# Logits of nine of twelve tiles move from TensorE to VectorE, and the choice of the first two slots is made one expert later

**Profiler page.** One profiled execution on the slowest core, in us unless ns is written; L12 is line 12 of the kernel. 1 busy time (PEld: TensorE's weight loads), 2 busy tenths in 40 slices (PEclk: granted clock), 3 DMA queues, 4 the chain that ended last, 5 costly groups with the idle time before them and its releaser, 6 DMA issues. The chain is left out here.

```text
span 866.3 us, 12983 instructions
## 1 busy us (share of the span) xinstructions
PE 835.8 (96%) x4635; PEld 748.8 (86%) x4635; DVE 481.0 (56%) x943; ACT 423.4 (49%) x805; POOL 213.8 (25%) x260
## 2 busy tenths in 40 slices
PE   5699999999999999999999999999999999999996
PEld 4689999898989999898989899898998778888884
DVE  2785675652357564325556433744645775798452
ACT  4685664642346363434546333242435454687451
POOL 7884532511143141214132100100000222111210
PEclk9899999999999999999999999999999999999999
DMA  4542443431144352204333220255610398994410
GB/s 162 201 146 77 143 160 122 161 117 51 57 138 138 119 182 78 93 25 149 106 135 117 103 85 25 86 167 210 226 42 37 128 380 303 391 331 144 141 36 26
DMA packets 50141, 119.93 MB, mean 138 GB/s; under 512 B 5047, under 2 KB 5063, under 8 KB 50064
## 3 DMA queue, kind: packets, MB, share of 16 engines
q1 hardware_dynamic: 45760, 108.44, 35.8%
q0 software_dynamic: 2576, 7.39, 2.5%
q10 hardware_dynamic: 1728, 3.15, 0.9%
HBM read 112.67 MB, written 7.08 MB: 138 GB/s over the span
## 5 line engine op out<-in xcount | busy, mean ns | idle before, releaser
L1537 PE MATMUL bank<-xTh,w1h 128*128 128x384 f32 (+2 forms) x544 | 181.1, 333 | 3.7 <-DVE xTl L1279 3.7
L1539 PE MATMUL bank<-xTh,w1l 128*128 128x384 f32 (+2 forms) x544 | 179.3, 330 | 0.0
L1538 PE MATMUL bank<-xTl,w1h 128*128 128x384 f32 (+2 forms) x544 | 179.2, 329 | 0.0
L1537 PE MATMUL bank<-w2h,hTh 128*128 128x512 f32 x384 | 153.9, 401 | 0.0
L1003 ACT ACTIVATE hTh<-bank 128x384 fp32r<-128x384 f32 (+2 forms) x136 | 64.4, 473 | 178.7 <-PE bank L1539 178.5
L1539 PE MATMUL bank<-w2h,hTl 128*128 128x512 f32 x384 | 150.6, 392 | 0.0
L1538 PE MATMUL bank<-w2l,hTh 128*128 128x512 f32 x384 | 150.0, 391 | 0.0
L1293 DVE SCALAR_TENSOR_TENSOR hTl<-bank,hTh 128x384 fp32r<-128x384 f32 (+2 forms) x136 | 72.3, 532 | 110.0 <-ACT hTh L1003 109.4
L1537 PEld LDWEIGHTS bank<-xTh,w1h 128*128 128x128 f32 x544 | 102.9, 189 | 4.9 <-DVE xTl L1279 4.3
L1538 PEld LDWEIGHTS bank<-xTl,w1h 128*128 128x128 f32 x544 | 103.0, 189 | 0.6
L1539 PEld LDWEIGHTS bank<-xTh,w1l 128*128 128x128 f32 x544 | 102.9, 189 | 0.0
(11 more groups left out here) (224 smaller groups left out, 1480.4 us busy)
## 6 DMA issues: line engine op xcount, KB each, us to landing
ring_a<-w1a SPq DMA_DIRECT2D x52, 512.0 KB, 4.0
ring_a<-w2a SPq DMA_DIRECT2D x52, 512.0 KB, 4.3
ring_b<-w1b SPq DMA_DIRECT2D x28, 512.0 KB, 7.8
raw_qk<-qk SPq DMA_DIRECT2D x48, 256.0 KB, 3.1
ring_b_more<-w2b SPq DMA_DIRECT2D x24, 512.0 KB, 6.2
ring_b<-w2b SPq DMA_DIRECT2D x12, 512.0 KB, 5.9
ring_b_more<-w1b SPq DMA_DIRECT2D x8, 512.0 KB, 6.2
raw_v<-v SPq DMA_DIRECT2D x12, 256.0 KB, 2.7
```

The costliest lines, as they stand in the source:

```text
L1537: eng.matmul(o, ah, bh, start=start, stop=False)
L1538: eng.matmul(o, ah, bl, start=False, stop=False)
L1539: return eng.matmul(o, al, bh, start=False, stop=stop)
```

**Timings so far.**

- median of 3 runs: 872.17 us (869.55 to 879.06)
- the profiled execution: 868.02 us, span 866.3 us
- TensorE busy: 835.8 us (96%)
- VectorE busy: 481.0 us (56%)
- ScalarE busy: 423.4 us (49%)
- 390 to 440 us of the span, attention and mixture together: PE 50.00, DVE 30.17, ACT 26.70 us busy
- 540 to 575 us, first expert of the last chunk: PE 34.34, DVE 21.37, ACT 10.01 us busy
- 575 to 609 us, second expert: PE 34.00, DVE 16.58, ACT 12.26 us busy
- 680 to 730 us, into the second mixture: PE 48.14, DVE 32.65 us busy, DMA share 0.84
- 730 to 866 us, the rest of it: PE 127.96, DVE 87.38 us busy, DMA share 0.51

**Task.**

```python
x = attention(q, k, v)               # 2 batches, 8 heads, 768 tokens, head size 64; window 128 and 4 sinks
x1 = sum_e p[:, e] * (relu(x @ w1a[e]) @ w2a[e])      # x: (1536, 512), 4 experts, F = 1024, all tokens
xn = x1 / (norm(x1) + 1e-6)
en = emb / (norm(emb) + 1e-6)                         # 8 expert embeddings of 512
logits = xn @ en.T / tau
idx = argmax(logits, axis=1)                          # each token goes to one expert
out = softmax(logits)[idx] * (relu(x1 @ w1b[idx]) @ w2b[idx])    # 8 experts, F = 1024
```

**Modification.** For tiles 0 to 8 TensorE's transposes, the copy out of PSUM, the squares on ScalarE and the logits' matmuls are gone. The stored tile is read back from DRAM into `x1_back`, and VectorE forms nine sums over 512 products: with each of the eight embeddings, which one DMA has broadcast to all partitions, and with the tile itself. The nine tiles' sums are spread over the ticks of the next chunk's mixture. ScalarE forms the norms of the broadcast embeddings, once. The early choice moves from the first to the second expert of the last chunk, and the prefetch of its weights to the third and fourth. Four routing buffers move to another part of SBUF, and the scratch for software DMA is set to 4096.

```diff
-        fetches = 4 * (u + 3 - len(uses)) if EARLY and u + 3 in (len(uses), len(uses) + 1) else None
+        fetches = 4 * (u + 2 - len(uses)) if EARLY and u + 2 in (len(uses), len(uses) + 1) else None
+        routes = EARLY and u + 3 == len(uses)
...
-            if EARLY and first_of_chunk and c + 1 == NC:
+            if routes:
                 if f == 2:
                     yield ("norms", 0, T0)
...
+    def with_dots(mixture, c):
+
+        steps = []
+        for g in range(FIRST[c - 1], FIRST[c]):
+            steps += [("load_x1", g)] + [None] * 2 + [("dot", g, k) for k in range(EB + 1)]
+        room = sum(s[0] == "tick" for s in mixture) - 36 if c + 1 < NC else 38
+        late = 8 if c + 1 < NC else 0
+        ticks = given = 0
+        for step in mixture:
+            yield step
+            if step[0] == "tick":
+                ticks += 1
+                while given < len(steps) and given * room < (ticks - late) * len(steps):
+                    if steps[given]:
+                        yield steps[given]
+                    given += 1
...
+                elif kind == "load_x1":
+                    g = step[1]
+                    once.wait_ge(lg_out, g)
+                    once.wait_ge(stored[g], 16)
+                    eng.dma_start(x1_back[:, :], x1[g * P:(g + 1) * P, :]).then_inc(x1_back_in, 16)
+                elif kind == "up" and near and step[1:] == (1, 0, 0):
+                    eng.dma_start(emb_b[:, :, :], emb.unsqueeze(0).broadcast_to([P, EB, D])).then_inc(emb_b_in, 16)
...
+                elif kind == "emb_square":
+                    e = step[1]
+                    once.wait_ge(emb_b_in, 16)
+                    once.wait_ge(emb_b_ss, e)
+                    eng.activation(x1_back[:, :], emb_b[:, e, :], ACT.Square,
+                                   accum_out=emb_norm[:, 0, e:e + 1]).then_inc(emb_b_ss, 1)
...
+                    if g < DOTS:
+                        continue
...
+                elif kind == "dot":
+
+                    _, g, k = step
+                    once.wait_ge(x1_back_in, 16 * (g + 1))
+                    with_, into = (emb_b[:, k, :], work[:, g, k:k + 1]) if k < EB else (x1_back[:, :], xsum[:, g:g + 1])
+                    once.wait_ge(dve_chain, dotted[0])
+                    dotted[0] = link(eng.tensor_tensor_reduce(
+                        out=x1T[:, :, :].rearrange("p k t -> p (k t)"), in0=x1_back[:, :], in1=with_, scale=1.0, scalar=0.0,
+                        op0=ALU.mult, op1=ALU.add, accum_out=into))
+                    if k == EB:
+                        once.wait_ge(dve_chain, dotted[0])
+                        eng.tensor_tensor(raw_logits[:, g, :], work[:, g, :], emb_norm[:, 2, :], ALU.mult).then_inc(lg_out, 1)
...
-                elif kind == "turn_x1":
+                elif kind == "turn_x1" and step[1] >= DOTS:
...
-    nc = bacc.Bacc("TRN2", target_bir_lowering=False, num_devices=1)
+    nc = bacc.Bacc("TRN2", target_bir_lowering=False, num_devices=1, dynamic_dma_scratch_size=4096)
```

More of the change, by code:

```diff
@@ L71, in gated_sink_attention_moe_moe @@
     T0 = FIRST[NC - 1]
+    DOTS = T0 if near else 0
     CMAX = max(CHUNKS) * P
@@ L227, in mixture_order @@
             yield ("prepare",)
-        if near and u == loads[1]:
+        if near and u == loads[2]:
             yield ("embeddings",)
-        fetches = 4 * (u + 3 - len(uses)) if EARLY and u + 3 in (len(uses), len(uses) + 1) else None
+        fetches = 4 * (u + 2 - len(uses)) if EARLY and u + 2 in (len(uses), len(uses) + 1) else None
+        routes = EARLY and u + 3 == len(uses)
         for f in range(FT):
             yield ("up", u, f, 0)
-            if near and u == loads[1] and f == 4:
+            if near and u == loads[1]:
+                yield ("emb_square", f)
+            if near and u == loads[2] and f == 4:
                 yield ("turn_e",)
@@ L236, in mixture_order @@
                 yield ("turn_x1", FIRST[c] - 1)
-            if first_of_chunk and c and f == 1:
+            if first_of_chunk and c and f == 1 and FIRST[c] > DOTS:
                 yield ("logits_x1", FIRST[c] - 1)
-            if EARLY and first_of_chunk and c + 1 == NC:
+            if routes:
                 if f == 2:
@@ L262, in mixture_order @@
                     yield ("turn_x1", FIRST[c] + t - 1)
-                if last_of_chunk and t and part == 5:
+                if last_of_chunk and t and part == 5 and FIRST[c] + t > DOTS:
                     yield ("logits_x1", FIRST[c] + t - 1)
-                if EARLY and first_of_chunk and c + 1 == NC:
+                if routes:
                     if t == 0 and part == 0:
@@ L308, in mixture_order @@
                     yield ("up_b", 1, 1, k)
+    def with_dots(mixture, c):
[13 more added lines that the diff above has]
+                    given += 1
+        assert given == len(steps)
     plan = [] if near else [("embeddings",), ("turn_e",)]
@@ L340, in gated_sink_attention_moe_moe @@
         mixture = [s for v in together for s in mixture_order(v)]
+        if DOTS and uses[together[0]][0]:
+            mixture = list(with_dots(mixture, uses[together[0]][0]))
         total = sum(s[0] == "tick" for s in mixture)
@@ L360, in gated_sink_attention_moe_moe @@
     kept_nth = {n: k + 1 for k, n in enumerate(n for n in range(UNITS) if has_sinks(n // PAIRS))}
-    misc_users = [s for s in plan if s[0] in ("embeddings", "turn_e", "turn_sinks", "turn_x1", "logits_x1")]
+    misc_users = [s for s in plan if s[0] in ("embeddings", "turn_e", "turn_sinks", "logits_x1")
+                  or s[0] == "turn_x1" and s[1] >= DOTS]
     misc_no = {s: n for n, s in enumerate(misc_users)}
@@ L384, in tile_nth, with turned_nth @@
         return tiles_before[u] + t - uses[u][2] + 1
+    def turned_nth(g):
+        return max(g + 1 - DOTS, 0)
     def last_use(c):
@@ L425, in gated_sink_attention_moe_moe @@
         e8 = sb("e8", [P, 3, EB], F32)
-        ended = sb("ended", [P, SLOTS, EB], F32)
         slot_e = sb("slot_e", [P, 3, SLOTS], F32)
         steer = sb("steer", [P, 3, SLOTS], I32)
-        begun = sb("begun", [P, G, SLOTS + 1], F32)
         mod_b = sb("mod_b", [P, G], BF16)
         parts_b = sb("parts_b", [P, 3, G], BF16)
-        sent = sb("sent", [P, 3, G, SLOTS], BF16)
         slot_gate = sb("slot_gate", [P, SLOTS], F32)
@@ L437, in gated_sink_attention_moe_moe @@
         slot_in = sb("slot_in", [P, 2, SLOTS], I32)
-        there = sb("there", [P, G, P], BF16)
         e_pick = sb("e_pick", [P, EB], F32)
@@ L492, in gated_sink_attention_moe_moe @@
             sink_t = sb("sink_t", [96, P], F32R, where)
+            x1_back = sb("x1_back", [P, D], F32, where)
+            emb_b = sb("emb_b", [P, EB, D], F32, where)
+            emb_norm = sb("emb_norm", [P, 3, EB], F32, where)
         where.close()
@@ L508, in gated_sink_attention_moe_moe @@
         hsTl = sb("hsTl", [P, FT, P], F32R, second)
+        there = sb("there", [P, G, P], BF16, second)
+        ended = sb("ended", [P, SLOTS, EB], F32, second)
+        begun = sb("begun", [P, G, SLOTS + 1], F32, second)
+        sent = sb("sent", [P, 3, G, SLOTS], BF16, second)
         if near:
@@ L550, in gated_sink_attention_moe_moe @@
         dve_chain = sem("dve_chain")
+        emb_b_in, x1_back_in, emb_b_ss, emb_b_rt = (sem(n) for n in ("emb_b_in", "x1_back_in", "emb_b_ss", "emb_b_rt"))
         route_consts, shifted, expd = sem("route_consts"), sem("shifted"), sem("expd")
@@ L921, in act_program @@
                     eng.activation(misc_bank[0:EB, 0:D], emb_in, ACT.Square, accum_out=emb_sq[:, 0:1]).then_inc(emb_ss, 1)
+                    if near:
+                        once.wait_ge(emb_b_ss, EB)
                     once.wait_ge(emb_ss, 1)
                     eng.activation(emb_sq[:, 1:2], emb_sq[:, 0:1], ACT.Sqrt).then_inc(emb_rt, 1)
+                    if near:
+                        eng.activation(emb_norm[:, 1, :], emb_norm[:, 0, :], ACT.Sqrt).then_inc(emb_b_rt, 1)
+                elif kind == "emb_square":
[4 more added lines that the diff above has]
+                                   accum_out=emb_norm[:, 0, e:e + 1]).then_inc(emb_b_ss, 1)
                 elif kind == "split_qk":
@@ L1010, in act_program @@
                     eng.dma_start(x1[g * P:(g + 1) * P, :], acc[:, t, :]).then_inc(stored[g], 16)
-                    if g:
-                        once.wait_ge(x1_sq, g)
-                        once.wait_ge(x1_lg, g)
+                    if g < DOTS:
+                        continue
+                    if g > DOTS:
+                        once.wait_ge(x1_sq, turned_nth(g - 1))
+                        once.wait_ge(x1_lg, turned_nth(g - 1))
                     elif near:
                         once.wait_ge(turned_e, 1)
+                        once.wait_ge(lg_out, DOTS)
                     squares = h_sb[:, 0:D] if EARLY and g == G - 1 else x1T[:, :, :].rearrange("p k t -> p (k t)")
@@ L1018, in act_program @@
                     if g < G - 1:
```

(32 more changed lines are left out.)

**Forecast.** The prediction took TensorE to bound the kernel through the first mixture. From 872.2 us it took off 11.9 and added 2.0, giving 862.3, lowered to 861.5 us for a possibly high starting median; range 856 to 869 us.

**Effect.** The edit saved 1.5% of the run time.

The kernel after took 857.44 us (median of 4 runs, 856.48 to 859.76); the kernel before, with one more run, 871.44 us. The ratio is 0.9852, with a 95% interval of 0.9813 to 0.989: 1.5% faster. Later the kernel before was run eighteen times beside the experiments, with a median of 869.94 us (867.62 to 876.72), and the changed kernel again, 857.79 us; that puts the gain at 12.15 us (ratio 0.9858, 0.9836 to 0.988). The experiments are read against that.

The account below looks back on a forecast made before the run.

Parts of the forecast that it names:

- TensorE's row is the bound: Through the first mixture TensorE is busy without a gap, so what leaves its row should leave the time: 11.9 us.
- The transposes and logit instructions of nine tiles: On TensorE in the first mixture: transposes cost 0.43 us and logit instructions 0.89 us, 1.32 us a tile, 11.9 us in nine.
- the sums would fit on VectorE: 81 sums at 0.65 us, 53 us in all, some 18 us a chunk, fit in VectorE's free time in the first two chunks.
- VectorE would come late now and then in the last chunk's first expert: With VectorE at 31 of 34 us there, hidden values or accumulations come late now and then: 1.5 us charged.
- the later choice: Last chunk's experts: the later choice and prefetch still land ahead of their use; 0.5 us charged for them.
- the second mixture stays as it was: The second mixture, after the first, was said to stay unchanged; the sum has no term for it.
- The level that the sum started from: Whole kernel before: 872.2 us, a median thought perhaps a little high since the profiled execution stood at 868.0 us.

**Why the prediction was right.**

The forecast was 861.5 us, 856 to 869, with faster by over 1% the likeliest. It came out at 857.44 us, 1.5% faster, inside the range and below its middle.

**That TensorE's row is the bound, and that what leaves it leaves the time: right, and the main cause.** The transposes and logit instructions of nine tiles were put at 1.32 us a tile, 11.9 us in all. With that work put back as idle instructions and everything else of the change kept, the kernel took 869.45 us against 857.79 us of the changed kernel beside it: 11.7 us. By the distance from VectorE's first to its last accumulation of the first mixture, which leaves out the start and the end of a run, it is 600.76 less 588.29, 12.5 us, or 1.39 us a tile. The two parts were put at 0.43 and 0.89 us a tile; with the transposes alone put back the kernel took 861.13 us, 3.3 us more, which leaves 8.3 us for the logit instructions, 0.37 and 0.92 us a tile. By the distance between the accumulations it is 4.1 and 8.4 us, 0.45 and 0.93 us a tile.

Why instructions of eight columns cost so much is argued from rows and was not tested. Each of them has a weight load of 128 columns. In the kernel with the work put back eight took 0.81 us, 0.10 us each, and the four transposes, which have 128 columns and a load of 128 each, took 0.36 us, 0.09 us each: sixteen times the columns cost no more. Each load of a logit instruction lasted 0.19 us and overlapped its neighbours. The Trainium skill (TensorE: Matmul & The Clock Gate, "LDWEIGHTS (loading the stationary operand)") puts a load at its columns over 1.2 GHz, which would be 0.107 us for 128. The trace agrees in the distance, 0.10 us, though not in the duration that it records, 0.19 us.

**That the sums would fit on VectorE: right.** They were put at 0.65 us each, 53 us in all. Their median was 0.69 us, but some took up to 1.28 us, and all of them 61.8 us. That term was 17% too small; the slack took it. On the whole VectorE was busy for 59.8 us more, where time in which two of its instructions overlap counts once. From 390 to 440 us VectorE went from 30.17 to 40.67 us and TensorE had no gap. The Trainium skill (VectorE: DVE Perf Modes, "The TRN2 errata — SBUF-src ops pay a fixed extra latency per instruction") gives (N + 151) / 0.96 ns for a tensor_tensor add of N fp32 elements, 691 ns for 512. The trace has the same 691 ns as the median of the sums with an embedding, which multiply and add up, and 81 ns for the read of the accumulator behind each.

**That VectorE would come late now and then in the last chunk's first expert, at a charge of 1.5 us: right, in size and place.** TensorE waited 1.61 us there, 1.4 us in a second profile, for an accumulation behind the sums. The engine was less full than forecast, 28.66 us of 35 where 31 of 34 had been expected. What the trace shows ahead of the wait is narrower than a full engine: there is one buffer for tiles read back, so VectorE stood 1.62 us until tile 8, the last of the nine, had landed, and the accumulation came behind that tile's nine sums. That this stand was the trigger is argued from the order of the rows; no run took it away. With the sums and TensorE's work both there, the distance from the first to the last accumulation was 2.0 us longer than before; without the sums, but with the later choice, it was 0.2 us longer. So the sums cost 1.8 us and the later choice 0.2 us, against 1.5 and 0.5 us forecast.

**That the second mixture stays as it was: this step missed.** Its work did stay: from the last accumulation of the first mixture to VectorE's last gating, its scaling of the last slot's result, 190.0 us passed in the second profile of the changed kernel, 190.2 us before. But the end of the run became 2.2 us shorter, and the scratch for software DMA, which the sum gave no term, does it. With the scratch alone set to 4096 in the kernel before, it took 867.23 us against 869.37 us beside it, and 5.18 us instead of 7.44 us passed from the last gating to the end. The scratch's share in the timed runs is less sure than in the traces (ratio 0.9956 to 1.0003).

**The level that the sum started from was high.** It took 872.2 us, the median of three runs, and lowered the result by less than a microsecond for it. Eighteen later runs gave 869.94 us, some 1.5 us less than the level used. With the 2.2 us of the end and the 0.6 us by which TensorE's row gave more than forecast, that is why the result lies some 4 us under the forecast.

Together: 12.5 us off TensorE's row, 1.8 us back for the sums, 0.2 us for the later choice, 2.2 us off the end. That is 12.7 us, where the runs side by side gave 12.15 us (869.94 less 857.79). The start of a run alone varies by more than the difference: the first accumulation began at 69.93 us in one profile of the kernel before and at 74.08 us in another.

**What to carry to other kernels.**

Where one engine's row has no gaps, price small instructions by the distance between starts of their neighbours with and without them, not by their columns: eight matmul instructions of eight columns took as long as three and a half of 512. Here an engine with 40% of its time free took over work at five times its cost and gave back only 1.8 us of the gain, where its plan was fullest; a second buffer for tiles read back would be the first thing to try here, and was not tried. Read every line of a diff, the compile options too: by the traces, the smallest one here had a sixth of the gain.

**What the runs showed that was not expected.**

- The size of the software DMA's scratch changes the time after the last scatter. The span went on for 3.6 us after its last DMA packet with the default and 1.3 us with 4096, with nothing in between that the profile shows on any engine. What is done in that time is open.
- The granted clock at the start differs between executions of one kernel, and the highest runs go with a low one: 876.72 us of the kernel before had a mean granted clock of 0.983 and 867.75 us of the kernel with the transposes put back 0.984, where the other runs beside them had 0.989 to 0.996. In the profile of the kernel with the transposes put back, the stretch from 33 to 60 us ran at 0.50, the lower of the two levels (1.2 of 2.4 GHz), where the kernel before had 0.88. Its first accumulation came at 78.61 us instead of the changed kernel's 71.03 us, and the run took 867.75 us where the median was 861.13 us. The windows of that kernel and of the kernel before:

```profile
33.00:60.00 27.00, 23.38 (x111) 23.39 (x111) 14.91 (x41) 11.60 (x30) 14.97 (x17) 0.50 0.39 126
```

```profile
33.00:60.00 27.00, 23.08 (x177) 22.62 (x178) 21.82 (x61) 18.88 (x52) 21.27 (x24) 0.88 0.50 166
```

- In the first profile of the changed kernel TensorE waited 1.94 us near the end for the low halves of the last slot's weights. Soon after, its granted clock was 0.50 for 3.4 us, in which its 512-column matmuls stood 0.43 us apart instead of 0.23 us. Neither was in its second profile, and that run took 3.6 us less (856.16 against 859.76 us). That the wait brought the lower clock is not shown: behind the wait of 1.61 us in the last chunk the granted clock stayed at 1.00. So the two profiles of before and after differ by only 8.3 us in their spans, though the kernels differ by 12: one pair of profiles is a poor measure of a change of 1%. The rows of that place, TensorE's timeline:

```profile
838.37 0.47 PE L1609 MATMUL bank<-w2h,hsTh 128*128 128x512 f32 x1 [1.94 <-DVE w2l L1549]
838.68 0.39 PE L1610 MATMUL bank<-w2l,hsTh 128*128 128x512 f32 x1
...
839.28 0.63 PE L1609 MATMUL bank<-w2h,hsTh 128*128 128x512 f32 x1
839.70 0.63 PE L1610 MATMUL bank<-w2l,hsTh 128*128 128x512 f32 x1
```
